# Gate products taken inside the attention loop, and ten slots for the weights of the soft stage

### What is the reference?

```
# 1 attention within clusters; B=2, H=8, S=768, D=64, 16 centroids per head
q_assign = argmax(qn @ cn.T); k_assign = argmax(kn @ cn.T)     # qn, kn, cn normalised
scores = where(q_assign == k_assign, q @ k.T / 8, -1e9)
x = softmax(scores) @ v                    # 1536 tokens x 512 after joining the heads
# 2 routed experts, top 2 of 8; w1 (8,512,1024), w2 (8,1024,512)
logits = x @ w_gate;  scale = log1p(exp(x @ w_noise))
top2 of logits + scale * noise;  softmax over the two
out[token] += weight * (relu(x[token] @ w1[e]) @ w2[e])
# 3 soft mixture, 8 experts x 4 slots = 32; its own w1, w2 of the same shapes
logits = x @ phi;  d = softmax over tokens;  slot_input = d.T @ x     # 32 x 512
slot_out[e] = relu(slot_input[e] @ w1[e]) @ w2[e]
out = softmax over slots(logits) @ slot_out
```

### What does the change do?

It has five parts.

1. In attention, behind the three transposes of a group, PE multiplies the same `out_t` tiles by a 128x32 matrix `gate_w`, which holds the unit's rows of `w_gate` and `w_noise` for each of the two heads and zeros elsewhere. The result goes into columns 384 to 479 of the bank `prep`. DVE scales it by the same reciprocals as `x_all` and adds it up over the four units of a batch in `gates`. SP loads the weights and the noise at the start.
2. The stage of gates in routing goes. `lg` is now one addition of the two heads' gates.
3. POOL does nothing in routing any more. DVE makes the first expert's low parts at the start of the experts' block: two quarters ahead of splitting x, two behind it. ACT's order of high parts changes.
4. The soft mixture has ten slots: both rooms' eight and two more. `EARLY` is six: four w1 loads as before, two more when the last expert's first layer is done, the last two in the soft block. w2 of experts 0 and 1 goes to the two added slots and waits for nothing; w2 of expert e goes over w1 of expert e-2. `phi` is loaded in the experts' block.
5. In the soft mixture the four products of `comb` (L1348) and the transposes of it (L1253) move: the products behind the copy of the first layer's result, the transposes between the second layer's experts 3 and 4.

```
 attention, PE:
+                    if group == 0:
+                        pe.wait_ge(gate_loaded, 80)
+                    u = group // 2 % U4
                     for t in range(HALF):
-                        last = nc.tensor.transpose(back[...], out_t[:, t * P:(t + 1) * P], k["ident"][:, :])
+                        nc.tensor.transpose(back[...], out_t[:, t * P:(t + 1) * P], k["ident"][:, :])
+                    for t in range(HALF):
+                        last = nc.tensor.matmul(gate_ps[:, 2 * t:2 * t + 2, :], out_t[:, t * P:(t + 1) * P],
+                                                gate_w[:, u, :, :], start=True, stop=True)
                     last.then_inc(back_done, 1)
 attention, DVE, behind the x_all product:
+                    nc.vector.tensor_tensor(gates if u == 0 else gate_part, gate_ps, rden (broadcast), ALU.mult).then_inc(x_done, 1)
+                    if u > 0:
+                        dve.wait_ge(x_done, group + 1)
+                        nc.vector.tensor_tensor(gates, gates, gate_part, ALU.add).then_inc(gate_link, 1)
 attention, SP, behind the loads of units 0 and 1:
+            sp.wait_ge(gate_clear, 1)
+            four loads into gate_w (32-byte runs), one of the noise into shared.nz
 routing:
-            turn / project / logits on PE, their copies on ACT and DVE, cut_lo of all quarters on POOL
-            step(v.tensor_copy(lg, logits))
+            step(v.tensor_tensor(lg, shared.gates[:, :, 0, :], shared.gates[:, :, 1, :], ALU.add))
 routing, ACT: cut_hi of quarter 2 behind the Ln, quarters 3, 0, 1 behind the last Exp
 experts, DVE:
+            for q in (0, 1):
+                shared.cut_lo(dve, nc.vector, 0, q, 4)
             for c in range(KC):
                 turn_lo(0, c)
+            for q in (2, 3):
+                shared.cut_lo(dve, nc.vector, 0, q, 4)
 experts, SP:
             sp.wait_ge(gathered, GATHER)
+            sp.dma_start(shared.phi, phi)
...
             sp.wait_ge(y_done, off * KC)
+            for u in range(4): shared.load_soft(sp, v1, u)
+            sp.wait_ge(h_done, (off + n) * FC)
+            for u in range(4, 6): shared.load_soft(sp, v1, u)
 soft mixture, SP:
-            phi, x2 in three parts, w1 of 4 to 7, w2 of u behind h_step u + 1
+            x2 in three parts, w1 of 6 and 7, then
+            for e in range(E):
+                if e >= EXTRA:
+                    sp.wait_ge(h_step, e - EXTRA + 1)
+                sp.dma_start(w2s[e], w2[e]).then_inc(w2_loaded[e], 16)
 soft mixture, PE: turn_comb() called at e == E // 2 of the second layer
 soft mixture, DVE: comb4 products behind the copy of hs
```

More of the change, by code:

```diff
@@ L124, in make_constants, with attention @@
     assert n + 8 == N_CONST
-def attention(nc, s, k, const_done, q, kk, v, centroids, w1, w2, x_all, dram, shared, start, finish):
+def attention(nc, s, k, const_done, q, kk, v, centroids, w_gate, w_noise, noise, w1, w2, x_all, dram, shared, start, finish):
     T, C, D = s.T, s.C, s.D
@@ L560, in _, with routing @@
                     prepare(u, slot)
-def routing(nc, s, k, x_all, w_gate, w_noise, noise, w1, w2, dram, shared):
-    NT, E, KC, T = s.NT, s.E, s.KC, s.T
-    U4 = s.UNITS // s.B
+def routing(nc, s, k, w1, w2, shared):
+    NT, E = s.NT, s.E
     GROUP = 3
[L575 to L578, removed]
+    assert 2 * NT % GROUP == 0 and NT % GROUP == 0
     with ExitStack() as ctx:
@@ L1299, in _ @@
             nc.scalar.activation(si[:, :], si_ps, ACT.Copy).then_inc(si_copied, 1)
+            act.wait_ge(h_step, E)
+            nc.scalar.activation(hs[:, 0:512], h_ps[0], ACT.Copy).then_inc(hs_ready, 1)
             for g in range(G):
@@ L1360, in _ @@
             v.tensor_copy(hs[:, 512:1024], h_ps[1]).then_inc(hs_ready, 1)
+            for q in range(Q):
+                ins = v.tensor_tensor(comb4[:, :, q, :], comb[:, :, :], col(row_max[:, :]), ALU.mult)
+            ins.then_inc(comb_ready, 1)
             dve.wait_ge(ht_done, 1)
@@ L1372 @@
 class Shared:
-    EARLY = 4
+    EARLY = 6
     def __init__(self, nc, ctx, s):
@@ L1383, in __init__ @@
         self.w_raw, self.w_hi, self.w_lo = [], [], []
-        plain, self.parts = self.weight_room(ctx, 0)
-        half = self.cols // 2
-        self.soft_slots = [plain[:, j * half:(j + 1) * half] for j in range(self.EARLY)]
+        self.soft_slots = []
+        self.parts = self.weight_room(ctx, 0)
         self.counts = sb("counts_sb", [1, 2, s.E], I32)
@@ L1403, in weight_room, with load_soft, hold_gates @@
         self.w_lo.append(parts[:, 1, :])
-        return plain, parts
+        half = self.cols // 2
+        for j in (0, 2, 1, 3):
+            self.soft_slots.append(plain[:, j * half:(j + 1) * half])
+        return parts
+    def load_soft(self, sp, v1, u):
+        sp.dma_start(self.soft_slots[u].rearrange("p (c n) -> p c n", c=self.s.KC), v1[u].rearrange("(c p) n -> p c n", p=P)).then_inc(self.slot_loaded[u], 16)
+    def hold_gates(self, ctx):
+        s = self.s
+        self.gates = ctx.enter_context(self.nc.sbuf_tensor("gates", [P, s.NT, 2, 2 * s.E], F32))
+        self.nz = ctx.enter_context(self.nc.sbuf_tensor("nz", [P, s.NT, s.E], F32))
     def hold_second(self, ctx):
@@ L1457, in build @@
             x_all = sb("x_all", [P, 1 + s.UNITS, s.T, P])
-            attention(nc, s, k, const_done, q, k_in, v, centroids, w1, w2, x_all, dram, shared, start, finish)
-            routing(nc, s, k, x_all, w_gate, w_noise, noise, w1, w2, dram, shared)
-        experts(nc, s, k, w1, w2, v1, dram, shared)
-        soft_mixture(nc, s, k, phi, v1, v2, dram, shared, out)
+            shared.hold_gates(front)
+            attention(nc, s, k, const_done, q, k_in, v, centroids, w_gate, w_noise, noise, w1, w2, x_all, dram, shared, start, finish)
+            routing(nc, s, k, w1, w2, shared)
+        shared.hold_second(ctx)
+        experts(nc, s, k, w1, w2, v1, phi, dram, shared)
+        soft_mixture(nc, s, k, v1, v2, dram, shared, out)
 _INS = ["q", "k", "v", "centroids", "moe_w_gate", "moe_w_noise", "moe_noise", "moe_w1", "moe_w2",
```

165 lines of the change are left out of this document (61 added, 104 removed).

### What does the profiler show before the change?

The page is one execution under the profiler, slowest core; times in us unless marked ns, Lnnn a source line. Parts: engine busy times, 40 slices in busy tenths (PEclk is TensorE's granted clock), DMA queues, the critical chain, the costliest instruction groups (busy, mean ns, idle before and its releaser), DMA issues. The chain is left out here.

```text
span 790.4 us, 10811 instructions
## 1 busy us (share of the span) xinstructions
PE 675.3 (85%) x4040; PEld 545.9 (69%) x4040; DVE 378.5 (48%) x602; ACT 335.7 (42%) x603; POOL 244.5 (31%) x310
## 2 busy tenths in 40 slices
PE   3899999999999953349999999999999999179657
PEld 2767676767666642349999999999999996053202
DVE  4677686786876525813535353535353520042102
ACT  5576766766756535013525252525252511031001
POOL 8845626438250024250141414141414042000000
PEclk9999999999999966659999999999999999577969
DMA  8402030230222040073282827282828295395993
GB/s 199 149 1 66 15 80 21 61 81 21 61 71 77 21 131 0 0 231 81 75 226 82 218 79 222 77 223 75 226 73 228 67 312 159 106 412 176 390 372 161
DMA packets 71106, 105.23 MB, mean 133 GB/s; under 512 B 30936, under 2 KB 39128, under 8 KB 70672
## 3 DMA queue, kind: packets, MB, share of 16 engines
q1 hardware_dynamic: 62304, 86.17, 32.8%
q0 software_dynamic: 8752, 18.38, 10.2%
HBM read 87.54 MB, written 16.99 MB: 132 GB/s over the span
## 5 line engine op out<-in xcount | busy, mean ns | idle before, releaser
L914 POOL DMA_INDIRECT y_sums<-y_rows,give x32 | 52.0, 1625 | 211.9 <-ACT y_rows L1007 195.2
L429 DVE TENSOR_REDUCE row_max<-psum_a 128x1 f32<-128x768 f32 x96 | 91.7, 956 | 50.4 <-PE psum_a L516 49.6
L344 ACT ACTIVATE probs<-psum_a,row_max 128x768 f32<-128x768 f32 x96 | 86.8, 904 | 33.3 <-DVE row_max L429 32.4
L516 PE MATMUL psum_a<-w_parts 96*128 96x384 f32 (+1 forms) x384 | 94.2, 368 | 3.1 <-DVE w_parts L407 3.0
L932 PE MATMUL psum_c<-x_hi,w_parts 128*128 128x416 f32 x256 | 91.7, 358 | 1.2 <-DVE x_lo L1051 1.2
L934 PE MATMUL psum_c<-x_lo,w_parts 128*128 128x416 f32 x256 | 91.1, 356 | 0.0
L933 PE MATMUL psum_c<-x_hi,w_parts 128*128 128x416 f32 x256 | 90.7, 354 | 0.0
L1067 DVE SCALAR_TENSOR_TENSOR h_lo<-psum_c,h_hi 128x416 fp32r<-128x416 f32 x64 | 37.8, 591 | 101.4 <-ACT h_hi L1017 101.4
L526 PE MATMUL psum_a<-ident,probs 128*128 128x128 f32 x576 | 82.0, 276 | 2.7 <-DVE p_t L433 2.4
L932 PE MATMUL psum_c<-h_hi,w_parts 128*128 128x416 f32 x224 | 79.9, 357 | 0.0
L1425 DVE TENSOR_TENSOR w_parts<-w_plain,w_parts 128x2048 fp32r<-128x2048 f32 x28 | 64.1, 2290 | 32.6 <-ACT w_parts L1421 32.6
(11 more groups left out here) (222 smaller groups left out, 1029.4 us busy)
## 6 DMA issues: line engine op xcount, KB each, us to landing
w_plain<-in_moe_w SPq DMA_DIRECT2D x32, 1024.0 KB, 8.5
w_plain<-in_moe_w SPq DMA_DIRECT2D x8, 2048.0 KB, 17.0
soft_slot<-in_moe_w SPq DMA_DIRECT2D x8, 2048.0 KB, 20.3
y_sums<-zeros POOLq DMA_DIRECT2D x13, 256.0 KB, 4.0
early_room<-in_q SPq DMA_DIRECT2D x16, 192.0 KB, 3.9
early_room<-in_k SPq DMA_DIRECT2D x16, 192.0 KB, 4.2
early_room<-in_v SPq DMA_DIRECT2D x16, 192.0 KB, 2.5
x_rows<-x_all SPq DMA_DIRECT2D x8, 384.0 KB, 3.6
```

Of the source, the lines that this page charges most:

```text
L344: nc.scalar.activation(probs[step % RING][:, :, :], sc[step % 2], ACT.Exp, bias=row_max[:, step % 4:step % 4 + 1], accum_out=den[:, step % ...
L429: nc.vector.tensor_reduce(row_max[:, step % 4:step % 4 + 1], sc[step % 2], AX.XY, ALU.max, negate=True).then_inc(max_done, 1)
L516: last = nc.tensor.matmul(sc[step % 2][:, c, :], a[par][:, h, t * P:(t + 1) * P], b[par][:, h, c * HALF * P:(c + 1) * HALF * P], start=(i ...
```

### What were the times without the change?

| | us |
|---|---|
| median of 3 runs | 793.76 (792.25 to 795.51) |
| the profiled execution, device time | 792.17 |
| its span | 790.4 |
| PE busy | 675.3 (85%) |
| DVE busy | 378.5 (48%) |
| ACT busy | 335.7 (42%) |
| POOL busy | 244.5 (31%) |

### What was predicted before the run?

Attention was taken as bound by PE, the soft mixture's second layer by loads. Span 790.4 + 11.6 - 23.2 - 7.0 + 2.3 - 11.5 = 762.6 us; 1.8 around the span and 1.6 to the median made 766.0, range 757 to 774.

### What happened to the run time?

Change in run time: -4.0%.

The changed kernel takes 762.44 us (median of 4 runs, 758.99 to 763.77), the kernel before 793.0 beside it. The ratio is 0.9604, with a 95% interval of 0.9564 to 0.9644: 3.96% faster. The forecast was 766.0 in a range of 757 to 774. The profiled execution took 763.77, with a span of 762.0; the sum had made that 764.4 and 762.6.

A forecast was written before the change was run, and what follows sets the result against it.

The forecast's parts named there:

- Gate products: Attention: three added products a group cost PE 0.69 us, 10.35 over 15 groups, plus 1.25 behind the last: 11.6 us.
- DVE covered: Attention: DVE's two added instructions a group cost nothing inside the loop, with 1.1 us of cover left at L499.
- Rival D: Attention: DVE's added work makes DVE or the bank `prep` the bound; 797 us; chance 0.06 with other ways to no gain.
- The stage of gates: Between attention and routing: the gate stage goes, only a block's border of 1.30 us stays; gain 23.2 us.
- POOL idle in routing: Routing: two DVE steps that wait for POOL become short, gaining 3.7 and 3.3 us, together 7.0 us.
- Low parts on DVE: Start of the experts: POOL's copy and gathers wait for one of DVE's first two low parts; cost 2.3 us.
- rival A: The gathers aren't held up, or PE's idle time in attention takes in part of the gate products; 761 to 764; chance 0.17.
- the pair behind the splitting: Experts: DVE's other two low parts, 4.6 us, end before the first h needs DVE; hidden, 0.5 us to spare.
- Ten slots: Soft mixture's second layer: six w2 loads instead of eight behind `h_step` 1; gain 10.8 us, 11.5 with `phi` and `comb`.
- rival B: Gathers wait for both low parts, and the loads of slots 4 and 5 disturb the scatters; 770 us; chance 0.14.
- PE keeps up: Soft mixture's second layer: PE is waiting again before the last expert's load arrives, at 761.1 us.
- Rival C: The soft mixture's second layer becomes bound by PE and not by loads; 776 us; chance 0.08.

The follow-up runs named there:

- Kernel 5: Kernel 1 with PE issuing each of the three gate products of a group twice, DVE's work unchanged; 774.33 us.
- kernel 1: The changed kernel with one addition, each engine passing the two counts it loads in `experts` through a maximum with 0; base of the others; 762.08 us.
- kernel 6: Kernel 1 with DVE scaling the gates three times in every group, twice into spare tiles; 762.91 us.
- kernel 7: Kernel 1 with DVE's first two low parts waiting for a small memset that POOL runs behind its four gathers; 757.92 us.
- Kernel 11: Kernel 1 with POOL making all four low parts in routing and DVE none at the start of the experts; 774.75 us.
- kernel 2: Kernel 1 with DVE's first two low parts waiting for a semaphore count in POOL's instruction stream behind its four first gathers; 762.22 us.
- Kernel 9: Kernel 1 with every w2 load waiting for `h_step`, also those of experts 0 and 1 into the two added slots; 773.11 us.
- kernel 10: Kernel 1 with four w1 loads ahead of the soft block in place of six; 760.56 us.
- kernel 3: Kernel 1 with the transposes of `comb` moved from between experts 3 and 4 of the second layer to just ahead of expert 7; 760.27 us.
- kernel 4: Kernel 1 with the edits of kernel 2 and kernel 3 together; 758.52 us.
- kernel 8: Kernel 1 with the edits of kernel 7 and kernel 3 together; 756.85 us.

### Why was the prediction right?

**Gate products: right in kind, 1.5 us too dear.** "As PE has no other work to give up, I take it in full": it had to be taken so. Kernel 5 shows it twice over, and PE's idle time was not used. The term that was mis-sized is the 0.69 us a group, from 0.115 an instruction: the first six cost 0.60 to 0.61 (9.1 us over 15 groups, for 10.35). The price of the next six in kernel 5, 0.67, is near the forecast. The last group's tail was 2.27 us for 1.22, +1.05 for 1.25. The 0.9 us gained ahead of the first group isn't steady: that group came at 55.3 to 55.7 in kernels 1, 5 and 6, and at 52.8 in kernel 7.

**DVE covered: right,** by kernel 6. Rival D is out: the stretch of 15 groups doesn't change when the work added on DVE is doubled.

**The stage of gates: right.** It gave 23.6 us for 23.2; the border cost 0.95 and not 1.30. Why it is shorter was not tested.

**POOL idle in routing: right,** 6.98 us for 7.0, the wait for PE's L657 behind the first step included (1.06 us). Kernel 11 shows it from the other side, four instructions of POOL and four held steps.

**Low parts on DVE: right mechanism, size 0.7 us short.** "By the row nearest to it, L769, which had to wait for one long instruction and got in behind it, I take one: 2.3 us." POOL's copy did get in behind one low part, but the gather behind it was then held by the second. The step that failed is to treat the copy as the only instruction at risk: kernel 2 shows two gathers held with no copy of indices beside them, kernel 7 the scatter behind them, and the stretch from the lists to the turn of x grew by 3.0. The Trainium skill, SBUF — State Buffer, Who interferes with whom, infers that descriptor generation is not held up by a two-input `tensor_tensor`. A whole gather is held here, 2.81 us (3.04 in kernel 2) for 1.10, each ending about a gather's length behind DVE's instruction. What of it is held, its reading of the indices or the writing of descriptors, no run separates, so the traces neither bear out nor refute that inference. The part of rival A in which the gathers aren't held is out.

That the pair behind the splitting is hidden was right: the first `h_lo` comes 5.11 us behind the first matmul in both traces (354.55 - 349.44 and 336.22 - 331.11). It holds POOL's gathers for the second chunk too, and nobody waits for those.

**Ten slots: right,** 36.7 us from the first w2 issue that waits to the last load, where 37 was forecast, and 11.1 us less up to the last expert. Kernel 9 takes the two slots' head start away and gives 11.0 us back. That the two early w1 loads disturb nothing was right (rival B's second part is out); by kernel 10 they hardly bring anything either.

**PE keeps up: right, but not for free.** Rival C lost: even with the first two experts at the lower clock in kernel 1, PE still waited 3.11 us for the last load. But the output began at the lower clock in the changed kernel's profiled execution, which is the +2.6 us at the end that the sum had not. The Trainium skill, TensorE: Matmul & The Clock Gate, HAM oscillation, ties this to idling between bursts. The changed kernel's trace agrees, as 0.50 follows the waits of 2.61 and 2.42 us; the others show that such waits don't settle it alone. Kernel 7 had waits of 2.79 and 2.14 us at the same place, and its last expert and output ran at the higher clock; kernel 1 fell to 0.53 at 723 us behind gaps of 0.8 and 0.6. Kernels 3, 4 and 8 filled the last wait with the transposes, and in all three the last expert and the whole output ran at full rate. Their medians are 1.8, 3.7 and 1.1 us below those of kernels 1, 2 and 7. Three traces against five of ten make it likely that the filled wait does it, and don't show it.

The sum's 762.6 against a span of 762.0 is closer than its terms: -1.5 in attention, -0.4 at the border, +0.7 at the gathers, +0.1 in the experts, -0.9 and -0.3 in the soft stage, +2.6 at the end, -0.9 at the start. They partly cancel, which is luck: +2.6 and the 0.8 of clock in the soft stage were not in the sum at all, and kernel 1's trace lacks the first. What `phi` gave can't be told from what two executions differ by, and neither it nor the moved products of `comb` had an experiment of its own.

### What carries over to other kernels?

Moving work to an idle engine can still be paid by a third: before giving DVE a long instruction, look at what POOL does at that moment, its gathers too, and order the two by a semaphore that an instruction on POOL's engine raises, not by a count that POOL's sequencer may raise ahead of it. Small matmuls put behind others on the engine that is the bound cost their full start-to-start time, even where that engine has short waits; moving them paid here because the stage they left went as a whole, 23.6 us for 10.1. Where loads set the end, count the loads behind the event that starts them, and put moved work of the waiting engine into the last wait rather than into an earlier place where it fills nothing; here the three kernels with it have medians 1.8, 3.7 and 1.1 us below those of the same kernels without.

### What did the runs show of the hardware?

- DVE's low part on 2048 columns (2.25 us) holds a gather of POOL to its end: 2.81 and 3.04 us for 1.10, and a scatter 3.66 for 1.66. POOL's part holds DVE's smallest steps likewise, 3.94 to 4.41 us for 0.17 to 0.26, a `TENSOR_SCALAR` on 8 columns with one input among them (4.19 for 0.17). Copies out of PSUM are not held: L771, 0.26 us at 316.47, ran inside POOL's second instruction.
- A DVE copy of 2048 columns with one input in SBUF (float32 into fp32r, 1.24 us) holds a gather too: 1.80 for 1.10.
- A semaphore count in POOL's instruction stream behind four gathers was visible to DVE by 317.43, while the second gather started at 317.56 and the fourth at 323.09. A memset of 0.13 us in its place was in order.
